# Output products of an attention stage in four column tiles of TensorE, and half of the key copies on another engine

## The edit

The output of a tile is made already transposed: the values and the states are now the weights, and the masked scores and turned queries are the moving data, 128 columns each. The 384 rows of the result are cut into twelve pieces of 32, and each piece goes to one of four column tiles (`tile_position`), so that four pieces at a time are worked on in turn. A piece that spans two heads takes two products. Values and states are held 64 wide for each head, and the pad is set to zero at the start. The result goes to one of two PSUM banks, tile by tile, and is read there by `high_x` and `low_x`; the copy to `y_row` and the three transposes are gone. The second of the two key copies of a tile goes from VectorE to ScalarE, between its two copies of queries, and the two key copies have a semaphore each.

```diff
...
     ks = place("ks", [P, RING, M])
-    vs = place("vs", [P, RING, M])
+    WIDE = 64
+    vs = place("vs", [P, RING, H, WIDE])
     qf = place("qf", [P, 2, H, 2, D])
...
     aT = place("aT", [P, H, P])
-    y_row = place("y_row", [P, M])
     gdec = place("gdec", [2 * D, NT, H])
-    state = place("state", [2 * D, 3, H, D])
+    state = place("state", [2 * D, 3, H, WIDE])
     stmp = place("stmp", [2 * D, H, D])
...
+    QUARTER = 32
+
+    def quarter_turns():
+
+        turns = [[None] * 4 for _ in range(8)]
+        for quarter in range(4):
+            at_turn = 0
+            for kk in range(KC):
+                pair, third = divmod(4 * kk + quarter, 3)
+                parts = (((2 * pair, 0),), ((2 * pair, QUARTER), (2 * pair + 1, D)), ((2 * pair + 1, 80),))[third]
+                steps = [(h, 2 * pair * WIDE + col, of_state) for of_state in (False, True) for h, col in parts]
+                for m, (h, col, of_state) in enumerate(steps):
+                    closes = (m == len(parts) - 1, m == len(steps) - 1)
+                    turns[at_turn][quarter] = (kk, h, col, m == 0, closes, of_state)
+                    at_turn += 1
+        return turns
+
+    quarters = quarter_turns()
+
     def past(s, ahead):
...
             wait(sp, u_done, outers_to(n - RING + 1))
-            sp.dma_start(shape3(vs[:, n % RING, :]), rows_of(v, n)).then_inc(v_in[n % RING], 16)
+            sp.dma_start(vs[:, n % RING, :, 0:D], rows_of(v, n)).then_inc(v_in[n % RING], 16)
...
         nc.gpsimd.memset(carry_last[:, :], 0.0).then_inc(consts, 1)
+        nc.gpsimd.memset(vs[:, :, :, D:WIDE], 0.0).then_inc(pads, 1)
+        nc.gpsimd.memset(state[:, :, :, D:WIDE], 0.0).then_inc(pads, 1)
         pool.wait_ge(consts, 4)
...
-        def copy_y(n):
+        def copy_k(n, hf):
+            act.wait_ge(kT_ps, 2 * n + hf + 1)
+            wait(act, scores, 2 * n - 1 + hf)
+            nc.scalar.copy(kT[:, hf * HH:(hf + 1) * HH, :],
+                           bank[1][0:2 * D, :].rearrange("p (h t) -> p h t", h=HH)).then_inc(kT_copied[hf], 1)
+
+        def high_x(n):
             act.wait_ge(y_done, n + 1)
-            wait(act, x_ps, n)
-            nc.scalar.copy(y_row[:, :], bank[6][:, 0:M]).then_inc(y_copied, 1)
-
-        def high_x(n):
-            act.wait_ge(x_ps, n + 1)
-            nc.scalar.copy(x_hi[:, n, :, :].rearrange("p k t -> p (k t)"), bank[7][:, 0:M]).then_inc(x_hi_done, 1)
+            nc.scalar.copy(x_hi[:, n, :, :].rearrange("p k t -> p (k t)"), bank[6 + n % 2][:, 0:M]).then_inc(x_hi_done, 1)
...
             j, at_tile = divmod(n, G)
-            if n >= 2:
-                high_x(n - 2)
             if n + 1 < NT:
...
                 magnitude_log(j + 2)
+            copy_k(n, 1)
             copy_q(n, 1)
...
             if n > 0:
-                copy_y(n - 1)
+                high_x(n - 1)
             if n + AHEAD < NT:
...
         act.wait_ge(q_ready, NT)
-        high_x(NT - 2)
         high_wout(0)
-        copy_y(NT - 1)
         high_x(NT - 1)
...
             nc.vector.tensor_copy(kT[:, hf * HH:(hf + 1) * HH, :],
-                                  bank[1][0:2 * D, :].rearrange("p (h t) -> p h t", h=HH)).then_inc(kT_copied, 1)
+                                  bank[1][0:2 * D, :].rearrange("p (h t) -> p h t", h=HH)).then_inc(kT_copied[hf], 1)
...
             dve.wait_ge(x_hi_done, n + 1)
-            nc.vector.tensor_tensor(x_lo[:, n, :, :].rearrange("p k t -> p (k t)"), bank[7][:, 0:M],
+            nc.vector.tensor_tensor(x_lo[:, n, :, :].rearrange("p k t -> p (k t)"), bank[6 + n % 2][:, 0:M],
                                     x_hi.bitcast(F32)[:, n, :, :].rearrange("p k t -> p (k t)"),
...
             if c > 0:
-                nc.vector.tensor_tensor(stmp[:, :, :], u, state[:, n % 3, :, :], ALU.add).then_inc(schain, 1)
+                nc.vector.tensor_tensor(stmp[:, :, :], u, state[:, n % 3, :, 0:D], ALU.add).then_inc(schain, 1)
                 dve.wait_ge(schain, b * (C - 2) + c)
                 u = stmp[:, :, :]
-            nc.vector.tensor_tensor(state[:, (n + 1) % 3, :, :], u,
+            nc.vector.tensor_tensor(state[:, (n + 1) % 3, :, 0:D], u,
                                     gdec[:, n, :, None].to_broadcast([2 * D, H, D]),
...
                 invert(j + 2)
-            copy_k(n, 1)
             if n + 1 < NT:
...
             pe.wait_ge(k_ready, n + 1)
-            wait(pe, kT_copied, 2 * n + hf)
+            wait(pe, kT_copied[1 - hf], n + hf)
             for h in range(HH):
...
                           kf[:, n % 2, h, :, :].rearrange("p s d -> p (s d)"),
-                          vs[:, n % RING, h * D:(h + 1) * D], start=True, stop=True)
+                          vs[:, n % RING, h, 0:D], start=True, stop=True)
             last.then_inc(u_done, 1)
...
         def score(n, hf):
-            pe.wait_ge(kT_copied, 2 * n + hf + 1)
+            pe.wait_ge(kT_copied[hf], n + 1)
             pe.wait_ge(qT_copied, 2 * n + hf + 1)
...
             pe.wait_ge(masked, 2 * n + 2)
-            wait(pe, y_copied, n)
+            wait(pe, x_copied, n - 1)
             if c > 0:
                 pe.wait_ge(state_ready, outers_to(n))
-            for h in range(H):
-                last = mm(bank[6][:, h * D:(h + 1) * D], aT[:, h, :], vs[:, n % RING, h * D:(h + 1) * D],
-                          start=True, stop=(c == 0))
-                if c > 0:
-                    last = mm(bank[6][:, h * D:(h + 1) * D], qT[:, n % 2, h, :], state[:, n % 3, h, :],
-                              start=False, stop=True)
+            values = vs[:, n % RING, :, :].rearrange("p h w -> p (h w)")
+            states = state[:, n % 3, :, :].rearrange("p h w -> p (h w)")
+            for turn in quarters:
+                for quarter, (kk, h, col, opens, closes, of_state) in enumerate(turn):
+                    if of_state and c == 0:
+                        continue
+                    dst = bank[6 + n % 2][quarter * QUARTER:(quarter + 1) * QUARTER, kk * P:(kk + 1) * P]
+                    weights, moving = (states, qT[:, n % 2, h, :]) if of_state else (values, aT[:, h, :])
+                    last = mm(dst, weights[:, col:col + QUARTER], moving, start=opens,
+                              stop=closes[c > 0], tile_position=(0, quarter * QUARTER))
             last.then_inc(y_done, 1)
-
-        def turn_rows(n):
-            pe.wait_ge(y_copied, n + 1)
-            wait(pe, x_copied, n)
-            for kk in range(KC):
-                last = nc.tensor.transpose(bank[7][:, kk * P:(kk + 1) * P], y_row[:, kk * P:(kk + 1) * P],
-                                           ident[:, :])
-            last.then_inc(x_ps, 1)
...
             score(n, 1)
-            if n > 0:
-                turn_rows(n - 1)
             if n + 2 < NT:
...
         output(NT - 1)
-        turn_rows(NT - 1)
...
```

More of the change, by code:

```diff
@@ L250, in build @@
     consts_v = sem("consts_v")
+    pads = sem("pads")
     a_in = [sem("a_in0"), sem("a_in1")]
@@ L293, in build @@
     qT_ps = sem("qT_ps")
-    kT_copied = sem("kT_copied")
+    kT_copied = [sem("kT_copied0"), sem("kT_copied1")]
     qT_copied = sem("qT_copied")
@@ L301, in build @@
     y_done = sem("y_done")
-    y_copied = sem("y_copied")
-    x_ps = sem("x_ps")
     x_copied = sem("x_copied")
@@ L1438, in _ @@
         pe.wait_ge(consts_v, 1)
+        pe.wait_ge(pads, 2)
         def phase(n, dst):
```

## The program it belongs to

```python
# q, k, v, a_re, a_im: batch 4, heads 8, sequence 768, head size 48
mag = np.sqrt(a_re * a_re + a_im * a_im)
scale = np.minimum(mag, 0.999) / (mag + 1e-06)
a_re_n, a_im_n = (a_re * scale, a_im * scale)
for t in range(S):
    ar, ai = (a_re_n[:, :, t, :, None], a_im_n[:, :, t, :, None])
    new_re = ar * S_re - ai * S_im
    new_im = ar * S_im + ai * S_re
    kv = np.einsum('bhd,bhe->bhde', k[:, :, t], v[:, :, t])
    S_re, S_im = (new_re + kv, new_im)
    y[:, :, t] = np.einsum('bhd,bhde->bhe', q[:, :, t], S_re)
x = y.transpose(0, 2, 1, 3).reshape(3072, 384)
h = x @ w_in                      # 384 x 2048
x = (h * np.cos(h)) @ w_out       # 2048 x 384
# then 8 experts, 384 x 1024 x 384, one for each row of x
```

## The kernel as it stood

| | before |
|---|---|
| time, median of 3 runs | 1136.02 us (1120.31 to 1140.7) |
| profiled execution, own time | 1135.06 us |
| its span | 1133.3 us |
| TensorE matmul busy | 1030.3 us, 91% |
| TensorE weight load busy | 965.4 us, 85% |
| VectorE busy | 581.8 us, 51% |
| ScalarE busy | 557.1 us, 49% |
| GpSimd busy | 351.5 us, 31% |
| chain that ended last | TensorE 82%, VectorE 7%, DMA 4%, ScalarE 3%, issue 3% |
| `output` in that chain (lines 1503 and 1506) | 3% and 3% |

### Profiler output for the unedited kernel

One profiled execution on the slowest core, in us unless ns is written; L12 is line 12 of the kernel. 1 busy time (PEld: TensorE's weight loads), 2 busy tenths in 40 slices (PEclk: granted clock), 3 DMA queues, 4 the chain that ended last, 5 costly groups with the idle time before them and its releaser, 6 DMA issues.

```text
span 1133.3 us, 20248 instructions
## 1 busy us (share of the span) xinstructions
PE 1030.3 (91%) x6215; PEld 965.4 (85%) x6216; DVE 581.8 (51%) x993; ACT 557.1 (49%) x1029; POOL 351.5 (31%) x342
## 2 busy tenths in 40 slices
PE   0489999999988999999999999995499999999996
PEld 0268888898987999999999999995479999999995
DVE  4578869986755554455554555554522222222221
ACT  5647657664436666666566666653022222222221
POOL 0124224342401546353443526260012222222211
PEclk9859979999968999999999999997599999999999
DMA  9225543532503766555463747473777767772110
GB/s 180 42 43 100 92 85 55 94 58 50 161 29 123 245 210 216 173 182 199 155 227 129 257 137 249 139 243 120 232 245 253 250 208 243 255 249 74 36 35 2
DMA packets 209973, 172.10 MB, mean 152 GB/s; under 512 B 152583, under 2 KB 157762, under 8 KB 209536
## 3 DMA queue, kind: packets, MB, share of 16 engines
q1 hardware_dynamic: 202832, 160.01, 48.8%
q0 software_dynamic: 3968, 10.82, 3.0%
q10 hardware_dynamic: 3120, 0.59, 0.4%
HBM read 111.58 MB, written 61.18 MB: 152 GB/s over the span
## 4 chain that ended last, share of the span: by engine, by line
PE 82%; DVE 7%; DMA 4%; issue 3%; ACT 3%; DVEq 0%; ACTq 0%; POOL 0%; POOLq 0%
PE bank L1551 18%; PE bank L1562 18%; PE bank L1689 12%; PE bank L1659 11%; PE bank L1503 3%; DMA wexp<-expert_parts 3%; PE bank L1506 3%; PE bank L1490 3%; PE bank L1667 2%; PE bank L1463 2%; PE bank L1480 1%; PE bank L1581 1%; PE bank L1470 1%; PE bank L1447 1%; PE bank L1448 1%
## 5 line engine op out<-in xcount | busy, mean ns | idle before, releaser
L1373 DVE SCALAR_TENSOR_TENSOR rr<-bank,rr 128x384 f32<-128x384 f32 x128 | 71.3, 557 | 141.8 <-ACT rr L898 141.6
L1551 PE MATMUL bank<-x_hi,win_lo 128*128 (+1 forms) x384 | 134.6, 350 | 2.8 <-DVE range L1359 2.8
L642 POOL CAST ew_hi<-ew_raw 128x512 fp32r<-128x512 f32 x96 | 63.4, 660 | 236.8 <-DMA ew_raw<-in_moe_w 236.7
L644 POOL TENSOR_TENSOR ew_lo<-ew_raw,ew_hi 128x512 fp32r<-128x512 f32 x96 | 130.3, 1357 | 15.0 <-issue 7.1
L1562 PE MATMUL bank<-wout_hi,g_lo 128*128 128x384 f32 x384 | 129.2, 337 | 2.0 <-DVE g_lo L1378 2.0
L1551 PE MATMUL bank<-x_hi,win_hi 128*128 (+1 forms) x384 | 130.8, 341 | 0.0
L1551 PE MATMUL bank<-x_lo,win_hi 128*128 (+1 forms) x384 | 130.6, 340 | 0.0
L1562 PE MATMUL bank<-wout_hi,g_hi 128*128 128x384 f32 x384 | 129.0, 336 | 0.0
L1562 PE MATMUL bank<-wout_lo,g_hi 128*128 128x384 f32 x384 | 128.7, 335 | 0.0
L1689 PE MATMUL bank<-wexp,hT_hi 128*128 x496 | 127.1, 338 | 0.0
L963 ACT CAST hT_hi<-bank 128x512 fp32r<-128x512 f32 x62 | 33.3, 590 | 185.2 <-PE bank L1667 185.2
(11 more groups left out here) (196 smaller groups left out, 2256.0 us busy)
## 6 DMA issues: line engine op xcount, KB each, us to landing
wexp<-expert_parts SPq DMA_DIRECT2D x96, 512.0 KB, 4.7
ew_raw<-in_moe_w SPq DMA_DIRECT2D x96, 256.0 KB, 3.0
expert_parts<-ew_hi SPq DMA_DIRECT2D x96, 256.0 KB, 2.0
expert_parts<-ew_lo SPq DMA_DIRECT2D x96, 256.0 KB, 2.4
ar<-in_a_re SPq DMA_DIRECT2D x24, 192.0 KB, 4.5
qs<-in_q SPq DMA_DIRECT2D x24, 192.0 KB, 2.9
ks<-in_k SPq DMA_DIRECT2D x24, 192.0 KB, 3.7
vs<-in_v SPq DMA_DIRECT2D x24, 192.0 KB, 2.7
```

Of the source, the lines that this page charges most:

```text
L642: nc.gpsimd.tensor_copy(ew_hi[:, i % PB, :], ew_raw[:, i % PB, :]).then_inc(piece_hi, 1)
L644: nc.gpsimd.tensor_tensor(ew_lo[:, i % PB, :], ew_raw[:, i % PB, :], ew_hi.bitcast(F32)[:, i % PB, :], ALU.subtract).then_inc(piece_split, 1)
L1373: nc.vector.scalar_tensor_tensor(out=r, in0=bank[f % HB][:, 0:GT], scalar=TURN, in1=r, op0=ALU.mult, op1=ALU.mult).then_inc(g_full, 1)
L1551: last = mm(bank[f % HB][:, 0:GT], w[:, kk, f * P:(f + 1) * P], x[:, bass.ds(g * G, G), kk, :], start=(m == 0), stop=(m == len(parts) - 1))
```

## Measured

Change in run time: -3.6%.

The changed kernel takes 1090.06 us (median of 4 runs, 1089.11 to 1091.09) against 1135.53 us: a ratio of 0.9643, 95% interval 0.9549 to 0.9737. It is 45 us faster; 28 were forecast.

The account below looks back on a forecast made before the run. TensorE was taken to set the attention stage's time; fourfold overlap saves 20 x 2.10 + 4 x 1.19 = 47 us there, 28 counted as saved: 1136 - 28 = 1108 us, range 1082 to 1165.

Parts of the forecast that it names:

- an overlap of three to four times: Attention output: the four column tiles overlap between threefold and fourfold; fourfold makes an output with state 1.73 us.
- The overlap of pairs only: Attention output: a product's two records follow each other, only neighbours overlap; 3.5 us an output, saving about 9 us.
- the 47 us saved on TensorE: Attention output at fourfold overlap: 20 x 2.10 + 4 x 1.19; not all arrives, as other engines' chains end the wait.
- half sentence: Key copy moved to ScalarE: takes load from VectorE, the fuller; ScalarE loses the copy of y, about even; no separate size.
- the 28: Whole kernel: 28 us of the 47 us on TensorE counted as saved, 1136 - 28 = 1108 us.
- the sum: Attention output: 20 tiles save 2.10 us and 4 save 1.19, 47 us on TensorE at fourfold overlap, 28 counted.

## Afterwards

### Why the prediction was right, and its size too small

The change replaced an output product with 48 moving columns and full-width weights by one with 32 weight columns and 128 moving ones, four column tiles in turn, and moved half of the key copies from VectorE to ScalarE. The kernel went from 1135.5 to 1090.1 us.

**The main cause is that the four column tiles work side by side.** The 64 records of an output with state take 1.89 us. With the same products issued column tile by column tile they take 5.91 us, and the kernel takes 1157.5 us: slower than before by 22 us. All of the gain, and 22 us more, hangs on the order, which decides whether neighbouring products lie on different column tiles. The prediction expected an overlap of three to four times; 5.91 / 1.89 is 3.1, and against 64 x 0.108 = 6.9 us in a row it is 3.7. The Trainium skill says in "TensorEngine Tiling (Array Packing)", section "Tiling Modes", that different tiles can execute weight loads and matmuls in parallel; this trace agrees, for products of 32-bit floats.

**The overlap of pairs only did not come.** The prediction kept as a case that the two records of a product, on one column tile, hold up the others, which would give 3.5 us. The timeline shows four first records starting together and the four second ones 0.11 us later. The Trainium skill's "TensorE: Matmul & The Clock Gate", section "The mechanism", has matmuls strictly in program order, start and end. Here that does not hold for the starts: with the column tiles one after the other, a record of column tile 1 started at 240.66 us, ahead of one of column tile 0 that started at 240.74 us and stands before it in the program.

**That not all of the 47 us saved on TensorE would arrive was right, and so was the reason.** In the late tiles that have no logarithms to form, where TensorE alone sets the step from one tile to the next, a step fell from 9.41 to 7.60 us, close to the 3.50 + 0.33 - 1.89 = 1.94 us taken off TensorE. In the middle tiles three steps in a row gained 1.2, 1.5 and 0.2 us. VectorE is busy for 138 of 150 us there, and TensorE's sums waited twelve times for it, 14.0 us in all, against three times, 4.6 us, before. Cutting most of VectorE's range reductions made the changed kernel 10.6 us faster (1079.5 us): 3.0 of that before the first output, the rest in the five tiles that hold such a reduction. So VectorE limits a good part of the tiles, not all: in one of the three steps above ScalarE's two reciprocals of 1.17 us stand in the chain too.

**The key copy was worth more than its half sentence.** Alone, in the kernel before, it gives 11 us; put back in the changed kernel it costs 8 us (1098.2 us). The column tiles, with the copy and the transposes that they made needless, give 37 us without it and 34 with it: the two parts nearly add up, and about three quarters of the gain belong to the column tiles. The prediction put no price on the key copy apart from the 28. Its 11 us go mostly with TensorE's clock: in the trace with the key copy alone moved, TensorE took 1012.5 us for as many records as took 1030.3 before, and at a like mean clock (0.947 to 0.948) two pairs of runs differ by 2 to 4 us only.

**The step that failed is the size: the sum priced every tile at the full clock.** It counted 28 of 47 us as saved, and all its rows came from a stretch with a granted clock of 1.00. The profile before has stretches at 0.50, in which an output took 6.9 us, so the change took off more there, and after it these stretches were shorter. By the timelines, the step from the output of tile 7 to that of tile 8 gave 7.3 us where the same step three tiles later gave 1.5, a difference of about 6. The end of the stage, from the output of tile 21 to the dense layer, gave 10.2 us for three steps, about 5 more than three steps at 1.8. In the first products of the dense layer, where before ran some six us at 0.50 and after three, came 1.1 us more. That is some 12 us (the start of the stage, at 0.50 until 85 us before and until 74 after, is not counted). By this estimate some 33 of the 45 us are left for the full clock, not far from the 28. These 12 us and the 11 of the key copy are in part the same: with the key copy alone moved, tile 7 to 8 fell from 16.66 to 10.83 us, though the output still had its old form (3.68 us there by the timeline, no longer 6.9). The runs point the same way: the kernel before took 1124.9 to 1130.6 us in the three of 13 runs with a mean granted clock of 0.947 to 0.949, and 1132.7 to 1141.7 us in the ten with 0.935 to 0.941; the changed kernel has 0.959 to 0.961 in all its runs and spreads over only 2 us. No run held the clock fixed, so this share is read from traces and not isolated; why the clock came back sooner after a wait of the same length is open.

### What to carry to other kernels

A product that moves few columns for each load of weights (48 for 128 here) can swap weights and moving data and be cut into column tiles. Price it by the columns that move, divided by the tiles at work (64 x 0.108 / 4 = 1.73 us here, 1.89 measured), and issue neighbours to different column tiles, since the same products in the wrong order were slower than no tiling at all (1157.5 us against 1135.6). When TensorE is relieved like this, look at once for the engine that is nearly as full: moving one 0.7 us copy away from it brought 8 to 11 us, in the kernel before mostly together with a TensorE clock that stayed longer at its upper level. And read the granted clock of the whole stage, not of the stretch that gives the cleanest rows: a shorter piece of work saves twice where the clock is at its lower level (by the timelines an output fell from 6.91 to 3.35 us there, and from 3.67 to 1.96 at the upper one).

### What the runs showed of the hardware that was not expected

Records of one column tile started ahead of records of another that stood before them in the program (240.66 us between 240.63 and 240.74), so even the output issued one column tile after the other took 5.91 us and not 6.9.

A record with 32 weight columns and 128 moving ones, four abreast, came every 0.030 us (1.89 / 64), while no kind of matmul record in the attention stage before came faster than 0.083 us (1.32 / 16).
